# Scores of two units issued together on TensorE in every second step of an attention pipeline

### Which function is being tuned?

```python
scores = scale * np.matmul(q, k.transpose(0, 1, 3, 2))
thresh = np.max(scores, axis=-1, keepdims=True) - tau
scores = np.where(scores >= thresh, scores, -1000000000.0)
scores = scores - np.max(scores, axis=-1, keepdims=True)
attn = np.exp(scores)
attn = attn / (np.sum(attn, axis=-1, keepdims=True) + 1e-09)
return np.matmul(attn, v)
```

### What does the change do?

In every even step TensorE issues the scores of the next two units; in odd steps none. The three score buffers, the waits of a score, the items of a step and the orders of the other engines stay as they are.

```diff
@@ -601,8 +601,9 @@
         pe.wait_ge(v_padded, 4)
         score(0)
         for n in range(len(STEPS)):
-            if n + 1 < UNITS:
-                score(n + 1)
+            for ahead in (n + 1, n + 2):
+                if n % 2 == 0 and ahead < UNITS:
+                    score(ahead)
             for k, item in enumerate(STEPS[n]):
                 fill(FIRST_OF_STEP[n] + k, item)
```

### Where does the old version spend its time?

The page is one execution under the profiler, slowest core; times in us unless marked ns, Lnnn a source line. Parts: engine busy times, 40 slices in busy tenths (PEclk is TensorE's granted clock), DMA queues, the critical chain, the costliest instruction groups (busy, mean ns, idle before and its releaser), DMA issues. The chain is left out here.

```text
span 949.9 us, 17152 instructions
## 1 busy us (share of the span) xinstructions
PE 903.1 (95%) x5916; PEld 696.8 (73%) x5916; DVE 696.5 (73%) x1384; ACT 568.0 (60%) x902; POOL 183.3 (19%) x189
## 2 busy tenths in 40 slices
PE   5999999999999985999999999999879999999998
PEld 2666666666666664888888888888659889788796
DVE  5988789878978837999999999999437544445443
ACT  3766666666666643999899899899425122131130
POOL 2311113211211103122221212222105022040100
PEclk9999999999999986999999999999969999999999
DMA  4322322322321445125543455301060020110101
GB/s 120 89 70 57 90 67 59 107 70 57 107 63 52 129 162 211 34 59 194 188 177 125 140 208 215 120 32 41 0 220 1 23 77 1 63 38 7 44 1 51
DMA packets 42808, 84.72 MB, mean 89 GB/s; under 512 B 7212, under 2 KB 15660, under 8 KB 42480
## 3 DMA queue, kind: packets, MB, share of 16 engines
q1 hardware_dynamic: 37504, 71.98, 23.8%
q0 software_dynamic: 4080, 9.71, 3.0%
q10 hardware_dynamic: 1152, 2.10, 0.7%
HBM read 71.44 MB, written 15.99 MB: 92 GB/s over the span
## 5 line engine op out<-in xcount | busy, mean ns | idle before, releaser
L434 ACT COPY probs_t<-banks 128x512 f32<-128x512 f32 (+1 forms) x192 | 104.5, 559 | 80.8 <-PE banks L538 63.5
L676 DVE TENSOR_REDUCE max_tau<-banks 128x1 f32<-128x576 f32 x144 | 107.9, 749 | 36.0 <-PE banks L480 28.8
L1256 DVE TENSOR_TENSOR up_low<-w,up_high 128x1024 fp32r<-128x1024 f32 x100 | 119.0, 1223 | 10.3 <-ACT up_high L1161 7.8
L1260 DVE TENSOR_TENSOR down_low<-w,down_high 128x1024 fp32r<-128x1024 f32 x100 | 117.8, 1219 | 8.3 <-ACT down_high L1183 7.9
L388 ACT ACTIVATE w<-banks,max_tau 128x576 f32<-128x576 f32 x144 | 107.3, 745 | 24.7 <-DVE max_tau L676 23.7
L1183 ACT CAST down_high<-w 128x1024 fp32r x100 | 105.1, 1053 | 23.1 <-PE banks L1319 23.1
L1161 ACT CAST up_high<-w 128x1024 fp32r (+1 forms) x100 | 104.0, 1052 | 12.3 <-PE banks L1319 11.6
L569 PE MATMUL banks<-probs_t,v_pair 128*64 128x144 f32 x1280 | 91.9, 291 | 0.7 <-ACT probs_t L434 0.7
L1317 PE MATMUL banks<-down_high,hidden_t_high 128*128 128x512 f32 x200 | 83.3, 416 | 1.3 <-ACT y_slot L1195 1.3
L1317 PE MATMUL banks<-up_high,x_slot_t_high 128*128 128x512 f32 x200 | 81.6, 408 | 2.5 <-DVE x_slot_t_low L1264 2.5
L569 PEld LDWEIGHTS banks<-probs_t,v_pair 128*64 128x64 f32 x1280 | 75.6, 137 | 11.0 <-issue 9.7
(11 more groups left out here) (231 smaller groups left out, 1982.9 us busy)
## 6 DMA issues: line engine op xcount, KB each, us to landing
w<-in_w SPq DMA_DIRECT2D x16, 2048.0 KB, 9.0
w<-in_q SPq DMA_DIRECT2D x32, 288.0 KB, 4.2
v_pair<-in_v SPq DMA_DIRECT2D x16, 256.0 KB, 2.7
x_rows_dram<-w SPq DMA_DIRECT2D x4, 1024.0 KB, 4.5
out<-y SPq DMA_DIRECT2D x8, 512.0 KB, 2.8
w<-in_k SPq DMA_DIRECT2D x8, 432.0 KB, 5.7
k_buf<-in_k SPq DMA_DIRECT2D x8, 432.0 KB, 4.9
y<-y_rows_dram SPq DMA_DIRECT2D x3, 1024.0 KB, 5.6
```

The lines of the kernel that those rows point to most:

```text
L434: nc.scalar.copy(out, src).then_inc(evacuated, 1)
L676: nc.vector.tensor_reduce(max_tau[:, n % 4, 0:1], scores(n), AX_XY, ALU.max, negate=True).then_inc(maxed, 1)
L1256: nc.vector.tensor_tensor(up_parts[1][j][:], raw_up(e, j), up_parts[0][j][:].bitcast(F32), ALU.subtract).then_inc(up_low, 1)
L1260: nc.vector.tensor_tensor(down_parts[1][j][:], raw_down(e, j), down_parts[0][j][:].bitcast(F32), ALU.subtract).then_inc(down_low, 1)
```

### How long did it take before?

| what | before |
|---|---|
| median of three runs | 949.86 us (949.56 to 951.84) |
| profiled execution, time / span | 951.61 us / 949.9 us |
| PE busy | 903.1 us (95%) |
| DVE busy | 696.5 us (73%) |
| ACT busy | 568.0 us (60%) |
| mean granted TensorE clock | 0.977 |

### What was expected?

The prediction took TensorE to bound the attention pipeline. Its terms, +14 and +4 us of waits less 7 us gained from back-to-back scores, gave 961 us; it predicted 960 us, 80% between 945 and 972, slower by over 0.3% at 0.67.

### Did it help?

New time over old: 1.0234, so slower.

The changed kernel took 973.29 us (median of 4 runs, 967.12 to 976.76) against 949.99 us for the kernel before (4 runs); the ratio is 1.0234, 95% interval 1.0179 to 1.0289. It is slower by 23 us.

What follows compares the result with a forecast made beforehand.

Steps and rivals of the forecast that it cites:

- the wait at 0.7: TensorE, second score after an even step's pv: only 0.58 and 0.68 us of work against near 2.0, so waits 0.7 us.
- mask waits at 14 and 4 us: Attention stage: 14 us behind even-step pv pieces (16 at 0.7 us, 16 at 0.15); 4 us in pairs of steps without pv.
- a gain of 7 us: TensorE in attention: back-to-back scores save part of an idle weight load, over some 55 of 72 pairs of steps, 7 us.
- TensorE stays the bound: Attention: TensorE, busy throughout a 40 us stretch, was expected to remain the bound in some 55 of 72 pairs of steps.
- 0.1 to 0.15 us forecast for a pair: Weight load behind a score idles 0.39 us; a score directly behind a score may save 0.1 to 0.15 us of it.
- +11: Forecast's attention terms together: +14 for waits after even-step pv, +4 in steps without pv, -7 for back-to-back scores; 961 us.
- waits of 4 us in steps without pv: Pairs of steps without pv: evacuation, exponential and mask in a row cost about 0.5 us, 8 times, 4 us.
- The way to the other side: Rival: scores overlap by 0.3 us in 60 pairs (18 us), waits half as long (9 us), 941 us; faster by over 0.3%: 0.22.

### Why was the prediction wrong in size and right in direction?

The forecast was 960 us (945 to 972), slower; the time was 973.29 us.

**The main cause, forecast rightly.** There are three score buffers, so the second score of a pair (that of unit n+2, issued in step n) waits for the mask of unit n-1, one mask later than a score in the old order waits for at this place. VectorE reaches that mask only behind the scaling of a pv of an even step and the maximum of the next unit. The forecast put the way from the end of that pv to the second score at about 2.0 us and the wait at 0.7; the trace has 1.88 us, and second scores later by 0.29 to 0.80. With the maximum taken ahead of the scaling, and the whole change otherwise kept, the time went from 973.29 to 957.85 us. By the ratios to the kernel before, 1.0234 and 1.0086, 14 of the 22 us lost hang on that order, some 3 of them as time at half clock. The forecast priced mask waits at 14 and 4 us; in the steady stretch of the trace they come to 2.49 us per two head pairs, eight times 19.9. That term was nearly right.

**The step that failed: the cost was counted on the three score buffers alone, with nothing for the two turning banks, so that a gain of 7 us was kept ("TensorE stays the bound").** The gain itself was larger than the 0.1 to 0.15 us forecast for a pair: a score directly behind a score adds 0.49 us instead of 0.68, which is 1.41 us per two head pairs or 11 us over the stage. But moving a score ahead also moves the fills of two steps together. Three fills in a row then meet two turning banks, and the third waits until ScalarE has emptied the first: 0.24 us on a pv behind two main units, and 1.17 us per two head pairs net (9.4 us over the stage), where the forecast had nothing. So some 2 us were left of the gain and not 7, and the steady terms add up to +18 us where the forecast had +11. That the wait counts was seen with pairs kept only in steps without the main mask wait: 954.28 against 948.81 us, slower, where the forecast's own terms (a gain of 0.13 us for each of 43 pairs, waits of 4 us in steps without pv) leave no loss. Its steady stretch took 37.26 us against 36.84, with waits for ScalarE alone on the list. With half of the main copy left out, TensorE's waits for ScalarE fell from 10.9 to 4.6 us and the steady stretch by 0.8 us, but the time fell by only 0.35%, against 0.26% for the same edit in the kernel before, with 13.7 us at half clock instead of 6.8; the exact price of the bank wait in the total is open.

**What the forecast took from one stretch for all.** It read a stretch without routing work and at full clock. In routing steps VectorE's small operations stand ahead of the mask as well, and five single scores waited 1.85 or 2.12 us. Even so, at full clock four head pairs with routing lost 4.6 us (88.68 against 84.04), hardly more than four steady ones (4.5). Two of the five waits were followed by TensorE at 1.2 GHz, 6.8 us in all in the attention stage, which had none before; that cost about 3 us, for which the forecast had no term. Between the first and the last reciprocal lie 15 head pairs. Of the 21.3 us that they lost, the steady rate gives 16.9, the first of them, in which the pipeline fills, 2.3 beyond that rate (19.22 against 15.75 us), and the clock about 3; the others lost some 1 us less. The clock is not the main cause: with the maximum taken ahead it stayed full, and the kernel was still 8 us slower than before. Some 2 of these 8 us are in the steady stretches (37.11 against 36.84 us per two head pairs). The rest lies in the first head pair and in those with routing, where waits for VectorE remain; how it divides between the two kinds of wait was not separated.

**The way to the other side**, 941 us, was an overlap of 0.3 us per pair of scores with waits half as long. The overlap measured 0.19 us, and the waits were full-sized. Even with pairs only where a pv separates the fills, and the maximum ahead, the kernel took 951.76 against 949.91 us.

In the trace one more score of the same shape (64 rows by 128 columns) directly behind another adds 0.49 us, while a score takes 0.68 us between 128 by 128 transposes, and 0.69 ahead of the last unit's 64 by 64 tiles (59.91 to 60.60 us). The Trainium skill's page "TensorEngine Tiling (Array Packing)", section "Key Properties", says that a change of tiling mode drains TensorE. The trace agrees so far as a change of shape costs about 0.19 us here; that a drain is what costs it, no run separates.

### What carries over to other kernels?

In in-order engines, issuing one producer earlier is two moves: it asks for its buffer sooner, and it pushes the work it passed closer together. Price both: count the buffers of the moved work against the queue of the engine that frees them (here three score buffers behind VectorE's order), and those of the passed work (here two banks against three fills in a row). If a saving at a change of work is 0.2 us, a wait of 0.24 us takes it back, and the order on the other engines has to be moved along with it: taking one maximum ahead was worth 14 us here.

### What was not expected of the hardware?

One wait of 1.85 and one of 2.12 us of TensorE, in a stage otherwise over 90% busy, each came with a stretch at half clock, which cost some 1.5 us each time; one more wait of 1.85 us and two of 2.12 us, in the same places of other batches, had none. What decides between them no run shows. The Trainium skill's page "TensorE: Matmul & The Clock Gate", section "A second HAM failure mode: psum-queue depth-cycling", says that short idle times between groups of matmuls can make the clock swing. The trace agrees so far as the kernel with these waits shows it in the attention stage (clock 0.74 and 0.70 in two windows of 5 us) and the kernel before does not. The wide spread of the changed kernel's runs goes with the clock: 967.12 us came at a mean clock of 0.981 and 976.76 us at 0.970.
